# Two thirds of a tile's transposes by VectorE and DMAs instead of TensorE, in a fused attention, gating and MLP kernel

## The diff under test

From tile two (the third tile) on, row blocks 0 and 1 are no longer transposed by TensorE. VectorE transposes 32x32 squares of the normalised block into `stage`; four DMAs store the squares at their transposed places in a DRAM buffer `xt_kept`, in runs of 32 floats; one DMA loads the block back to `stage`, from where ScalarE and VectorE make the halves. Block 2 stays on TensorE, and the blocks are rounded in the order 0, 2, 1. The first `up` of a tile is `up_first`: four products of high halves, four of the low weights, then four with `xt_lo`, for which alone it waits. Before the score products of unit `FIRST` (4), a product is issued seven times more.

```diff
+TURNED = 2
+def parts_of(n):
+    return (0, 1, 2) if n < 2 else (0, 2, 1)
...
+        def turned(s):
+            return stage[:, s, :]
+        def xt_source(n, s):
+            return stage[:, TURNED + s, :] if n > 1 and s < TURNED else xt_bank(n, s)
...
+            def put_blocks(n, s):
+                sp.wait_ge(turn_done[s], n - 1)
+                wait(sp, xt_in[s], 16 * (n - 3))
+                kept = xt_kept[n % 2, s].rearrange("(b f) k (a r) -> a f k b r", b=4, a=4)
+                for a in range(4):
+                    rows = slice(a * CHUNK, (a + 1) * CHUNK)
+                    sp.dma_start(kept[a], turned(s)[rows, :].rearrange("f (k b r) -> f k b r", b=4, r=CHUNK)).then_inc(
+                        xt_out[s], 16)
+            def get_blocks(n, s):
+                sp.wait_ge(xt_out[s], 16 * 4 * (n - 1))
+                wait(sp, xtlo_done, SUB * n if n > 2 else 0)
+                sp.dma_start(stage[:, TURNED + s, :], xt_kept[n % 2, s].rearrange("p k n -> p (k n)")).then_inc(
+                    xt_in[s], 16)
...
+                    if 1 < t + 1 < NT and s == 13:
+                        put_blocks(t + 1, 1)
+                        get_blocks(t + 1, 0)
                     load_w2(NB * t + s + RING - 1)
...
+                    if 1 < t + 1 < NT and s == 12:
+                        put_blocks(t + 1, 0)
+                    if 1 < t + 1 < NT and s == 13:
+                        get_blocks(t + 1, 1)
...
+                if U == FIRST:
+                    for _ in range(7):
+                        pe.matmul(scores_of(U)[0:CHUNK, 0, base:base + WIN], q_of(U)[0:D, 0, 0:CHUNK],
+                                  k_of(U)[0:D, 0, 0:WIN], start=True, stop=True)
...
+            def up_first(t):
+                pe.wait_ge(xthi_done, SUB * (t + 1))
+                cols, dst = slice(0, P), z[:, 0, 0:TILE]
...
+                for k in range(KB):
+                    pe.matmul(dst, w1[0][:, k, cols], xt_hi[:, k, :], start=k == 0, stop=False)
...
+                for k in range(KB):
+                    pe.matmul(dst, w1[1][:, k, cols], xt_hi[:, k, :], start=False, stop=False)
+                pe.wait_ge(xtlo_done, SUB * (t + 1))
+                for k in range(KB):
+                    last = pe.matmul(dst, w1[0][:, k, cols], xt_lo[:, k, :], start=False, stop=k == KB - 1)
+                last.then_inc(ch1_done, 1)
...
-                    up(t, s)
+                    if s == 0:
+                        up_first(t)
+                    else:
+                        up(t, s)
...
-                            for sub in range(SUB):
+                            for sub in range(TURNED if n > 1 else 0, SUB):
                                 transpose_xn(n, sub)
...
             def round_xt(n, s):
-                act.wait_ge(xt_done, SUB * n + s + 1)
+                if n > 1 and s < TURNED:
+                    act.wait_ge(xt_in[s], 16 * (n - 1))
+                else:
+                    act.wait_ge(xt_done, xt_transposed(n) + (s + 1 if n < 2 else s - TURNED + 1))
...
                 dve.tensor_scalar(xn(s), y_source(n, s), mean_var[:, s, 0:1], rstd[:, s:s + 1],
                                   ALU.subtract, ALU.mult).then_inc(xn_done, 1)
+                if n > 1 and s < TURNED:
+                    dve.wait_ge(xn_done, SUB * n + s + 1)
...
+                    dve.transpose(turned(s), xn(s)).then_inc(turn_done[s], 1)
```

More of the change, by code:

```diff
@@ L96, in norm_at, with build @@
     return {s + 1: sub for s, sub in project_at(t).items()}
+TURNED = 2
+def parts_of(n):
+    return (0, 1, 2) if n < 2 else (0, 2, 1)
 W1_AT = {0: 2, 1: 2, 2: 1, 3: 2, 4: 1, 9: 1, 10: 2, 11: 1}
 assert EARLY + sum(W1_AT.values()) == PIECES
-def build(nc, q_t, k_t, v_first, v_w, w_val, w_out, w_1, w_2, conv_t, g_t, ident_in, w2_kept, out):
+def build(nc, q_t, k_t, v_first, v_w, w_val, w_out, w_1, w_2, conv_t, g_t, ident_in, w2_kept, xt_kept, out):
     ctx = ExitStack()
@@ L246, in xt_bank, with xt_transposed @@
             return [m1[:, :], scores[:, 0, :], scores[:, 1, :]][s]
+        def turned(s):
+            return stage[:, s, :]
+        def xt_source(n, s):
+            return stage[:, TURNED + s, :] if n > 1 and s < TURNED else xt_bank(n, s)
+        def xt_transposed(n):
+            return SUB * min(n, 2) + (SUB - TURNED) * max(n - 2, 0)
         def stage_of(n):
@@ L277, in build @@
         xt_done, xthi_done, xtlo_done = sem("xt_done"), sem("xthi_done"), sem("xtlo_done")
+        turn_done = [sem(f"turn_done_{s}") for s in range(TURNED)]
+        xt_out = [sem(f"xt_out_{s}") for s in range(TURNED)]
+        xt_in = [sem(f"xt_in_{s}") for s in range(TURNED)]
         ch1_done, hidhi_done, hidlo_done, ch2_done = (
@@ L597, in up @@
                 last.then_inc(ch1_done, 1)
+            def up_first(t):
+                pe.wait_ge(xthi_done, SUB * (t + 1))
+                cols, dst = slice(0, P), z[:, 0, 0:TILE]
+                if t == 0:
+                    pe.wait_ge(xtlo_done, 2)
+                    pe.wait_ge(w_hi_done, EARLY)
+                for k in range(KB):
+                    pe.matmul(dst, w1[0][:, k, cols], xt_hi[:, k, :], start=k == 0, stop=False)
+                if t == 0:
+                    lo_wait(pe, EARLY - 1)
+                for k in range(KB):
[4 more added lines that the diff above has]
+                last.then_inc(ch1_done, 1)
             def down(t, j):
@@ L716, in first_tap @@
                     act.wait_ge(halo_done, n + 1)
-                    wait(act, xt_done, SUB * n)
+                    wait(act, xt_done, xt_transposed(n))
+                    for s in range(TURNED):
+                        wait(act, turn_done[s], n - 2)
                     if n == 0:
@@ L750, in round_xt @@
             def round_xt(n, s):
-                act.wait_ge(xt_done, SUB * n + s + 1)
+                if n > 1 and s < TURNED:
+                    act.wait_ge(xt_in[s], 16 * (n - 1))
+                else:
+                    act.wait_ge(xt_done, xt_transposed(n) + (s + 1 if n < 2 else s - TURNED + 1))
+                if s == 0:
+                    wait(act, ch1_done, NB * n)
                 act.activation(xt_hi[:, :, s * P:(s + 1) * P],
-                               xt_bank(n, s).rearrange("p (k n) -> p k n", k=KB), ACT.Copy).then_inc(xthi_done, 1)
+                               xt_source(n, s).rearrange("p (k n) -> p k n", k=KB), ACT.Copy).then_inc(xthi_done, 1)
             def relu_hi(t, j):
@@ L828, in _ @@
                     if s == NB - 1:
-                        for sub in range(SUB):
+                        for sub in parts_of(n):
                             round_xt(n, sub)
@@ L952, in normalize @@
                                   ALU.subtract, ALU.mult).then_inc(xn_done, 1)
+                if n > 1 and s < TURNED:
+                    dve.wait_ge(xn_done, SUB * n + s + 1)
+                    if n > 2:
+                        dve.wait_ge(xt_out[s], 16 * 4 * (n - 2))
+                    else:
+                        dve.wait_ge(w2_lo_done, NB)
+                    dve.transpose(turned(s), xn(s)).then_inc(turn_done[s], 1)
             def xt_lo_part(n, s):
-                dve.wait_ge(xthi_done, SUB * n + s + 1)
+                dve.wait_ge(xthi_done, SUB * n + parts_of(n).index(s) + 1)
                 cols = slice(s * P, (s + 1) * P)
-                dve.tensor_tensor(xt_lo[:, :, cols], xt_bank(n, s).rearrange("p (k n) -> p k n", k=KB),
+                dve.tensor_tensor(xt_lo[:, :, cols], xt_source(n, s).rearrange("p (k n) -> p k n", k=KB),
                                   xt_hi[:, :, cols].bitcast(F32), ALU.subtract).then_inc(xtlo_done, 1)
@@ L1176 @@
     w2_kept = nc.dram_tensor("w2_kept", (NB, P, 2, DM), F32, kind="Internal").ap()
-    build(nc, *handles, w2_kept, out)
+    xt_kept = nc.dram_tensor("xt_kept", (2, TURNED, P, KB, P), F32, kind="Internal").ap()
+    build(nc, *handles, w2_kept, xt_kept, out)
     result = run_bass_kernel_spmd(nc, [{f"in_{name}": a for name, a in arrays.items()}], core_ids=[0])
```

## The program it belongs to

```python
out[:, :, c_start:c_end] = np.matmul(softmax(scale * q_c @ k_full.T), v_full)    # per chunk, 8 heads
gate = 1.0 / (1.0 + np.exp(-causal_conv5(x, conv_w)))
x = (gate * (x @ w_val)) @ w_out
mu, var = np.mean(x, axis=-1, keepdims=True), np.mean((x - mu) ** 2, axis=-1, keepdims=True)
xn = (x - mu) / np.sqrt(var + 1e-06) * g_ln
out = x + np.maximum(xn @ w_ch1, 0.0) @ w_ch2      # 512 -> 2048 -> 512
```

## Baseline

| | |
|---|---|
| median of 3 runs | 756.18 us (755.95 to 759.35) |
| profiled execution | 757.58 us, span 755.8 us |
| TensorE matmul busy | 739.2 us, 98% of the span |
| TensorE weight load busy | 664.1 us, 88% |
| VectorE busy | 381.1 us, 50% |
| ScalarE busy | 220.8 us, 29% |
| chain that ended last | 94% TensorE, 3% DMA |
| DMA | 110.56 MB, mean 146 GB/s |

### Its profile

One profiled execution on the slowest core, in us unless ns is written; L12 is line 12 of the kernel. 1 busy time (PEld: TensorE's weight loads), 2 busy tenths in 40 slices (PEclk: granted clock), 3 DMA queues, 4 the chain that ended last, 5 costly groups with the idle time before them and its releaser, 6 DMA issues.

```text
span 755.8 us, 14115 instructions
## 1 busy us (share of the span) xinstructions
PE 739.2 (98%) x5915; PEld 664.1 (88%) x5915; DVE 381.1 (50%) x780; ACT 220.8 (29%) x396; POOL 155.3 (21%) x148
## 2 busy tenths in 40 slices
PE   6889999999999999999999999999999999999998
PEld 4868898899888998889988999889998989989997
DVE  5766864755356544666347652565634735123111
ACT  3766453223312323123222231213222222112110
POOL 4758445211121012110111101201011101100000
PEclk8799999999999999999999999999999999999999
DMA  7946944572244621555234632436223432224341
GB/s 234 300 135 209 329 152 169 168 250 91 85 161 140 202 86 69 184 162 170 85 119 141 202 139 84 155 119 215 87 82 105 154 112 84 86 103 160 112 139 70
DMA packets 37870, 110.56 MB, mean 146 GB/s; under 512 B 4528, under 2 KB 4656, under 8 KB 37808
## 3 DMA queue, kind: packets, MB, share of 16 engines
q1 hardware_dynamic: 37808, 109.67, 43.5%
HBM read 94.97 MB, written 14.68 MB: 145 GB/s over the span
## 4 chain that ended last, share of the span: by engine, by line
PE 94%; DMA 3%; DVE 1%; ACT 1%; issue 1%; POOL 1%; SPq 0%; DVEq 0%; POOLq 0%
PE acc L436 12%; PE acc L438 12%; PE acc L437 12%; PE z L436 12%; PE z L438 12%; PE z L437 12%; PE m L436 5%; PE m L438 5%; PE m L437 5%; PE m L506 2%; PE scores L454 2%; DMA v<-in_v_first 1%; PE scores L583 1%; PE scores L506 1%; DMA k<-in_k_t 1%
## 5 line engine op out<-in xcount | busy, mean ns | idle before, releaser
L962 DVE SCALAR_TENSOR_TENSOR hid_lo<-z,hid_hi 128x384 fp32r<-128x384 f32 x128 | 71.3, 557 | 275.5 <-ACT hid_hi L759 274.6
L436 PE MATMUL z<-xt_hi,w_hi 128*128 128x384 f32 x512 | 173.5, 339 | 0.9 <-DVE xt_lo L957 0.6
L438 PE MATMUL z<-xt_hi,w_lo 128*128 128x384 f32 x512 | 172.3, 336 | 0.0
L437 PE MATMUL z<-xt_lo,w_hi 128*128 128x384 f32 x512 | 172.1, 336 | 0.0
L759 ACT ACTIVATE hid_hi<-z 128x384 fp32r<-128x384 f32 x128 | 62.8, 490 | 349.5 <-PE z L438 349.5
L436 PE MATMUL acc<-w,hid_hi 128*128 128x512 f32 x384 | 152.8, 398 | 2.3 <-issue 2.3
L438 PE MATMUL acc<-w,hid_lo 128*128 128x512 f32 x384 | 151.6, 395 | 0.0
L437 PE MATMUL acc<-w,hid_hi 128*128 128x512 f32 x384 | 151.3, 394 | 0.0
L436 PEld LDWEIGHTS z<-xt_hi,w_hi 128*128 128x128 f32 x512 | 96.2, 188 | 7.5 <-DVE xt_lo L957 0.8
L437 PEld LDWEIGHTS z<-xt_lo,w_hi 128*128 128x128 f32 x512 | 96.2, 188 | 5.3
L438 PEld LDWEIGHTS z<-xt_hi,w_lo 128*128 128x128 f32 x512 | 96.2, 188 | 0.0
(11 more groups left out here) (140 smaller groups left out, 804.8 us busy)
## 6 DMA issues: line engine op xcount, KB each, us to landing
w<-w_kept SPq DMA_DIRECT2D x112, 512.0 KB, 3.3
k<-in_k_t SPq DMA_DIRECT2D x23, 384.0 KB, 6.4
w_kept<-w SPq DMA_DIRECT2D x16, 512.0 KB, 5.1
v<-in_v_w SPq DMA_DIRECT2D x20, 384.0 KB, 5.0
out_y<-y SPq DMA_DIRECT2D x24, 256.0 KB, 4.4
q<-in_q_t SPq DMA_DIRECT2D x23, 256.0 KB, 5.3
stage<-in_w SPq DMA_DIRECT2D x18, 256.0 KB, 5.0
y<-in_w SPq DMA_DIRECT2D x14, 256.0 KB, 4.5
```

The costliest lines, as they stand in the source:

```text
L436: pe.matmul(dst, sh, mh, start=first, stop=False)
L437: pe.matmul(dst, sh, ml, start=False, stop=False)
L438: return pe.matmul(dst, sl, mh, start=False, stop=last)
L962: dve.scalar_tensor_tensor(hid_lo[j % 2][:], z[:, j % 2, 0:TILE], 0.0, hid_hi[j % 2][:].bitcast(F32), ALU.max, ALU.subtract).then_inc(hidl ...
```

## Measured

Change in run time: -0.6%.

The kernel after takes 753.71 us (median of six runs, 751.28 to 755.39) against 758.15 us before on the same chip: a ratio of 0.994, 95% interval 0.9925 to 0.9955, 0.6% faster. The profiled execution took 754.29 us. From the page after: the span, the busy times and the DMA packets.

A forecast was written before the change was run, and what follows sets the result against it. The prediction took TensorE to bound the kernel: 756.2 us less 4.9 us for transposes and 0.5 us for new order and repeats gave 750.8 us; it predicted 751.5 us, range 749.5 to 764 us.

The forecast's parts named there:

- eight transposes off TensorE: At six of seven tile boundaries, eight of twelve transposes, about 0.10 us each, leave TensorE: 4.9 us gained.
- The trip of the blocks through DRAM: Before the next tile's first product, store, load and a 0.6 us rounding should just fit, or miss by a fraction.
- 225.8 us was forecast: Start of block one's store, after normalising from 224.32 us for 0.54 us and a transpose estimated at 0.8 us.
- 4.5 us were left: Time for block one's store in 128-byte runs, from some 9 us for two trips, one taken as 4.4 us.
- 4.4 us was assumed: Time in which a 256 KB transfer to DRAM lands, used for one of block one's two trips.
- The rival: Store takes 8 us, not 4.5; TensorE waits 3.5 us at six boundaries, 21 us: 772 us; slower by over 0.5%: 0.32.
- The short runs and the shared queue: Block one's store goes in 128-byte runs, far shorter than other transfers' rows, and weight loads share its queue; no separate size.
- 0.5 us for the new order and the seven repeats: At the wait before tile one's first product, high halves first and seven repeated small products together gain 0.5 us.
- 0.6 us wait: TensorE's longest wait for a vector result, before tile one's first product; the new order was to hide some of it.
- Splitting the three-term sum differently adds no product: In a tile's first products, the new split of the three-term sum gives TensorE no additional product.
- the start of the sum: The whole kernel's time before the change, 756.2 us, from which the forecast gains were subtracted.

## Review

### Why the prediction was right, and where it was not

**The main cause, eight transposes off TensorE, was foreseen.** TensorE bounds the kernel, and at six boundaries the time from the first transpose to the next product fell from 1.22 to 0.35 us. The forecast put 0.10 us on a transpose and 4.9 us on all; measured are 0.109 us and 5.2 us. With all transposes put back on TensorE and nothing else changed the kernel took 759.53 us, ratio 1.0033 to before, so the gain of 0.6% is gone without them (1.9 us of that traced execution is a stop that neither the kernel before nor the kernel after has). With the waits behind the transposes taken away, by storing in rows of 2 KB, which leaves the squares at untransposed places, or by loading block 1, which came back late, ahead of a weight load, the stretch from tile one's transposes to the end was 606.7 us, against 611.84 us before: the 5.2 us in full, in one execution of each.

**The trip of the blocks through DRAM "should just fit, or miss by a fraction of a microsecond": right.** At four of six boundaries TensorE waited 0.04 us or less, at two 0.4 and 0.2 us; with the slightly slower first products behind these waits that gave back 1.0 us. The store of block 1 began at 226.56 us where 225.8 us was forecast, at a boundary that stood 0.9 us later as a whole, so it was on time. For this store 4.5 us were left; from its start to the issue of the load, which waits for it, 4.1 to 4.3 us passed at five boundaries and 5.1 us at the worst, so the store took no longer. The loads landed in 4.0 us (median) where 4.4 us was assumed. The rival, a store of 8 us and a time of 772 us, fell. The short runs and the shared queue were named but not priced: 0.63 us of SyncE to issue each quarter of the store, and a load that stands behind a 512 KB weight load. Stores in runs of 2 KB, or the load issued ahead of the weights, each brought the waits to zero.

**The step that failed: 0.5 us for the new order and the seven repeats.** The forecast expected it at the 0.6 us wait before the first product of the first tile (tile zero, which it calls tile one). Nothing came of it there: TensorE's first product into `acc`, some 7 us further on, starts 8.83 us after the last transposes began, before and after, and 8.83 or 8.84 us in all eight traced kernels. It waits for the low half of the second weights, which GpSimd ends 0.1 us ahead of it. Without the repeats the first tile began 0.8 us earlier, and the wait before `acc` grew from 2.2 to 3.0 us. The 0.6 us lay ahead of another, longer wait and were not worth anything.

The order and the repeats did change the time in other places. With the old order and all else as in the kernel after the ratio was 0.9979 instead of 0.994. TensorE then waits for the low halves of the late block; with the high halves first it has 1.4 us of work while they come. The traces show 1.4 us of such waits against 0.7 us, and the rest of the difference is not shown: that traced execution, the fastest of ten, was not slower than the kernel after's. Without the repeats the ratio was 0.9997, and the traced span 4.4 us longer. Of these, 2.3 us come from TensorE stopping 0.9 us in each of two groups of short score products, hundreds of microseconds behind the place where the repeats stand, 1.2 us from a longer stretch at the lower clock in the first tile, and 0.9 us from late blocks and the first loads. With neither it was 1.0024. "Splitting the three-term sum differently adds no product" was true, and beside the point.

**What was not foreseen and cost time:** in the first tile TensorE ran at the lower level of its clock for some 3 us (granted clock 0.84 in the window of 50 to 60 us, 1.00 before), 1.5 us. All five traced kernels with the high halves first show this (0.82 to 0.90 in that window), the three with the old order do not (1.00). In each the engine had just waited 2.2 to 3.0 us, but so it had in the other three (2.2 to 2.3 us). That is one execution of each kernel, and the mean clock of the other executions does not tie it to the order. The five traced ones have means of 0.984 to 0.987; so have 9 of 35 executions of the kernel before and 8 of 20 of the kernels with the blocks through DRAM and the old order, while two of six of the kernel after have 0.990 and 0.991. What brings the stretch about stays open. The repeats do not: without them it was longer.

So the gain was forecast at 4.7 us (756.2 to 751.5 us) and measured at 4.4 us (758.15 to 753.71 us). Most of the 2.2 us between 751.5 and 753.71 us is the start of the sum: the median of three runs, 756.18 us, stood 2.0 us below that of six. That the gain agrees so closely is in part luck: 0.3 us more for the transposes, 1.0 us given back by the late block, nothing where 0.5 us was counted, and, in the traced execution, 1.5 us of clock. Two of the six runs, of a higher mean clock (0.990 and 0.991 against 0.986), did take 751.3 us. At a like mean clock the gain is larger, some 5 us: the kernel before took 759.1 us at 0.986 and 756.4 us at 0.991 (medians over the later experiments, whose chips may be others), the kernel after 754.0 and 751.3 us.

### What to carry to other kernels

Where one engine is busy 98% of the time, price a change by the instructions that it takes off that engine, and then ask of the new path only whether it arrives before that engine needs it; if it is late by a microsecond, look at issue time and at what stands ahead in the queue before the transfer's own time. Before counting a wait that goes away, look for the next wait on the same engine: if that one ends at a fixed time, the first was worth nothing. Put the part of the work that needs the late operand last. And where a long run of short instructions stands in an unrolled program, a few instructions more or less ahead of it can move a stop of a microsecond in or out of it: compare traces for waits without a releaser before crediting a change with such a difference.

### What the runs showed of the hardware

TensorE can stop in a dense run of short products without any wait in the program: without the seven repeats it stopped for 0.94 us behind the 117th of 128 matmul instructions of the score products. The DMA view of that run, in the half microsecond from 292.5 us, 1.5 us ahead of the stop:

```profile
DMA packets 1, 0.02 MB, mean 33 GB/s; under 512 B 0, under 2 KB 0, under 8 KB 0
...
q8 instruction: 1, 0.02, 14.8%
```

A packet of instructions moves there; 46 of them carry 0.75 MB over the span, 16 KB each. With the transposes back on TensorE one moved between 383.5 and 384 us, ahead of its stop of 1.87 us. In the kernel after such packets move too (in the half microseconds from 287.5 and 292.5 us) without a stop. The Trainium skill (Runtime: NRT & Kernel Launch, Instruction fetch mechanics) says that instructions are refilled in blocks of 16 KiB, 256 instructions, and that crossing a block is mostly hidden. The size of the packets agrees, and of the 46 or 47 packets of a trace at most two go with such a stop. The stops do stand at one fixed place of such blocks. Counted in the traces (matmul instructions, weight loads and semaphore instructions of TensorE), the two stops stand behind 5,570 and 9,922 instructions in both kernels without the repeats, 17 x 256 apart, and the one with the transposes back behind 7,105, which is 6 x 256 less one from the first. So all five have the same place in a block of 256, to within one. That TensorE waits there for a refill that comes late is argued from this, and from the 128 short matmul instructions at each stop, which with their weight loads are 256 instructions in 1.4 us. No run moved a block's end on purpose. If it holds, the cost here was 0.9 to 1.9 us a stop, and the seven repeats, which are 28 instructions on TensorE, helped in those two groups only by shifting where the blocks end.
